# Second expert's weights read during the first tiles, split sums for z, and routing work moved between stages

### What does this kernel compute?

```python
# attention: q, k, v are (4, 8, 576, 64), w_phi is (64, 128)
proj = x @ w_phi; proj -= max|proj|; phi(x) = concat(exp(proj), exp(-proj))
kv = phi(k)^T v;  z = sum(phi(k));  attn = phi(q) kv / (phi(q) z + 1e-6)
# first block: x is (4, 576, 512); U (576, 32), V (32, 576), w_ch1 (512, 2048), w_ch2 (2048, 512)
h = x^T U V;  u = x + h^T;  x = u + relu(u @ w_ch1) @ w_ch2
# second block: 8 experts, w1 (8, 512, 1024), w2 (8, 1024, 512)
logits = x @ w_gate;  local = sigmoid(x @ w_local)
for each batch, along its tokens s:
    fresh = argmax(logits[s]);  e = fresh if s == 0 or local[s] < 0.5 else the e of s - 1
    out[s] = softmax(logits[s])[e] * (relu(x[s] @ w1[e]) @ w2[e])
```

### Which lines change?

Seven things change.

- z: the product of a block-diagonal U (zeros in half of it) with the rows is replaced by products of 64 x 64 parts. Even steps go to one bank and odd steps, with the halves exchanged, to another ("odd"); VectorE copies the odd bank, and two matmuls with the identity add it to the even one ("z").
- The second expert is found in the FFN (`second`, `order`), and the experts are numbered with it second. Its weights are loaded after the first expert's, and split inside tiles 1 and 2 by instructions that stand in the straight code; the loop over tiles loads from the third expert on, and its table has three flags (up now, down later, down now) in place of one.
- Tile 0's first up chunks stand before and between the last transposes' gate parts and logits.
- `h_lo(1, 0)` moves ahead of the gather ids, and tile 1's later up chunks behind the one-hot product.
- The row one-hots of the first half of the tokens are made in FFN block 5 (`slots`, `first_rows`) instead of after it.
- The comparison table of tile sizes is written out per expert (`c_mult_e`).
- SBUF places of the staging buffers change, and a memset of u_pair is gone.

```diff
-        HOOKS = {(3, 11): "pick", (3, 12): "exp", (3, 13): "carry", (4, 0): "own", (4, 1): "count", (4, 7): "rank",
-                 (4, 8): "parts", (4, 10): "rows0", (4, 11): "rows1", (4, 13): "ids"}
+        HOOKS = {(3, 11): "pick", (3, 12): "exp", (3, 13): "carry", (4, 0): "own", (4, 1): "count", (4, 2): "second",
+                 (4, 3): "order", (4, 7): "rank",
+                 (4, 8): "parts", (4, 10): "rows0", (4, 11): "rows1", (4, 13): "ids",
+                 (5, 4): "slots", (5, 6): "first_rows"}
...
+            if b + 1 < NBLK:
+                if f in (6, 7) and (b + 1) * BLK % T == 0:
+                    jobs.append((("odd", "z")[f - 6], (b + 1) * BLK // T, 0))
             if b >= 1 and f == 3 + KC:
                 jobs.append(("logits", b - 1, 0))
...
             for n in range(2 * EP):
-                if n >= 2:
-                    sp.wait_ge(ew_lo, n - 1)
-                load_piece(expert, n, PRE_AT[n % 2])
+                if n == 2 * EP - 1:
+                    sp.wait_ge(ew_lo, 1)
+                load_piece(expert, n, PRE_AT[n])
+            sp.wait_ge(ew_lo, 2)
+            load_piece(second, 1, 1)
             store_x2(NBLK - 1)
+            sp.wait_ge(ew_lo, 3)
+            load_piece(second, 2, 2)
+            sp.wait_ge(ew_lo, 4)
+            load_piece(second, 0, 0)
+            sp.wait_ge(x2_stored, 16 * NBLK)
+            sp.wait_ge(lastT_done, BLK)
+            load_piece(second, 3, 3)
...
             tile_work(0)
-            tile_work(1, False)
+            piece_hi(1, 1, 0)
+            piece_hi(1, 1, 1)
+            h_relu(1, 0)
+            hT(1, 0)
+            h_relu(1, 1)
+            piece_hi(1, 1, 2)
+            hT(1, 1)
             x_hi(2)
+            piece_hi(1, 1, 3)
             tile_work(2)
             act.wait_ge(tables_ready, 1)
-            act.wait_ge(r_pe, 10)
-            prepare(2, 0)
             expert_steps(act, step)
...
-            for c in range(0, C, BLK):
-                cols = slice(c, c + BLK)
-                dve.tensor_tensor(oh_row[:, cols, :], lane[:, :].unsqueeze(1).to_broadcast([P, BLK, P]),
+            for c in range(0, T, BLK):
+                cols = slice(T + c, T + c + BLK)
+                dve.tensor_tensor(oh_row[:, c:c + BLK, :], lane[:, :].unsqueeze(1).to_broadcast([P, BLK, P]),
...
             weigh(0)
+            h_lo(1, 0)
             dve.wait_ge(r_pe, 9)
...
-            h_lo(1, 0)
...
+            piece_lo(1, 1, 0)
             h_lo(1, 1)
...
-            prepare(2, 0)
+            piece_lo(1, 1, 1)
             weigh(2)
+            piece_lo(1, 1, 2)
+            piece_lo(1, 1, 3)
             expert_steps(dve, step)
...
-                if kind == "z":
+                if kind == "odd":
+                    even = side_bank(None, n + 1)
+                    if n > 0:
+                        pe.wait_ge(side_out, n)
...
                     for t in range(T):
-                        mm = pe.matmul(dst[:, 0:DM], u_pair[:, t].rearrange("p a r -> p (a r)"), rows[:, b * T + t, :],
-                                       start=(t == 0), stop=(t == T - 1))
+                        for half, rr in enumerate(HALVES):
+                            to, at = (dst, HALVES[1 - half]) if t % 2 else (even, rr)
+                            zz = pe.matmul(to[at, 0:DM], u_pair[rr, t].rearrange("p a r -> p (a r)"),
+                                           rows[rr, b * T + t, :], start=(t < 2), stop=(t == T - 2))
+                        if t == T - 2:
+                            mm = zz
+                elif kind == "z":
+                    pe.wait_ge(side_out, jobs_before["odd", b, 0])
+                    for at, other in zip(HALVES, HALVES[::-1]):
+                        mm = pe.matmul(dst[at, 0:DM], ident[:, other], z_odd[:, :], start=False, stop=True)
...
             pe.wait_ge(early_known, 1)
+            pe.wait_ge(ew_lo, EP)
+            pe.wait_ge(xT_out, 1)
+            up_part(0, 0, range(1))
             pe.wait_ge(lastT_dve, 1)
             pe.wait_ge(lastT_act, 2)
             gate_parts(bank[:, LAST_BANKS[0]]).then_inc(last_parts, 1)
+            up_part(0, 0, range(1, 2))
             pe.wait_ge(last_parts_out, 1)
             add_up(bank[:, 7]).then_inc(last_logits, 1)
-
-            up_start(0, 0, 0)
+            up_part(0, 0, range(2, KC))
+            up_part(0, 1, range(1))
             to_ends(1)
-            up_rest(0, 0)
+            turn_h(0, 0)
+            up_part(0, 1, range(1, 2))
             to_carry(1)
+            up_part(0, 1, range(2, KC))
             down_start(0, 0, 0)
             to_ranks(1, 6)
             turn_h(0, 1)
             turn_x(1)
             down_part(0, 0, range(2, NEC))
             up_start(1, 0, 0)
-            up_rest(1, 0)
+            up_part(0, 1, range(1))
+            turn_h(1, 0)
             pe.wait_ge(oh_ab_ready, 1)
...
             mm.then_inc(r_pe, 1)
+            up_part(0, 1, range(1, KC))
             down_start(1, 0, 0)
```

More of the change, by code:

```diff
@@ L133, in moe_kernel @@
         least_cum = sb("least_cum", [P, E])
+        c_mult_e = sb("c_mult_e", [P, E, TP])
+        n1 = sb("n1", [P, E])
+        most_n1 = sb("most_n1", [P, 1])
+        pick_b = sb("pick_b", [P, 1])
+        low = sb("low", [P, 1])
+        high = sb("high", [P, 1])
+        delta0 = sb("delta0", [P, E])
+        slot0 = sb("slot0", [P, T])
+        slot0_i = sb("slot0_i", [P, T], I32)
         end_overlay()
@@ L149, in moe_kernel @@
         end_overlay()
-        sb("u_place", [P, T, 2, 2 * RANK])
+        sb("u_place", [P, EARLY_T, T, P], BF16)
+        overlay()
+        late_stage = sb("late_stage", [P, ECH])
+        end_overlay()
         v_hl = sb("v_hl", [4 * RANK, T, P], F32R)
@@ L283, in moe_kernel @@
         rows_flat = rows[:, :, :].rearrange("p c d -> p (c d)")
-        PRE_AT = (5 * DM, 9 * DM)
-        estage = rows[:, :, :].rearrange("p c d -> p (c d)")[:, 0:4 * ECH].rearrange("p (s w) -> p s w", s=4)
+        estage = [rows_flat[:, 4 * DM:4 * DM + ECH], rows_flat[:, 8 * DM:8 * DM + ECH], late_stage[:, :],
+                  rows_flat[:, 12 * DM:12 * DM + ECH]]
+        PRE_AT = (0, 1, 2, 0)
         bank = ctx.enter_context(nc.psum_tensor("bank", [P, 8, 512], F32))
@@ L458, in side_bank @@
         def side_bank(job, n):
-            if job[0] == "uT" and job[1] == 0:
+            if job is not None and job[0] == "uT" and job[1] == 0:
                 return bank[:, (2, 3, 0, 1)[job[2]]]
@@ L539, in _ @@
                 sp.dma_start(stage[:, n, :], w_ch1_rows[:, 0, WCH * n:WCH * n + WCH]).then_inc(wst_loaded[n], 16)
-            sp.wait_ge(u_zero, 1)
             for half in range(2):
-                part, rank = slice(HALF * half, HALF * half + HALF), slice(RANK * half, RANK * half + RANK)
+                part = slice(HALF * half, HALF * half + HALF)
                 for copy in range(2):
-                    sp.dma_start(u_pair[part, :, copy, rank], U.rearrange("(p t) r -> p t r", t=T)).then_inc(uv_loaded, 16)
-                    sp.dma_start(v_raw[2 * RANK * copy + RANK * half:2 * RANK * copy + RANK * half + RANK, :], V)\
+                    sp.dma_start(u_pair[part, :, copy, :], U.rearrange("(p t) r -> p t r", t=T)).then_inc(uv_loaded, 16)
+                    sp.dma_start(v_raw[2 * RANK * half + RANK * copy:2 * RANK * half + RANK * copy + RANK, :], V)\
                       .then_inc(uv_loaded, 16)
@@ L589, in _ @@
             expert = sp.value_load(first_expert[0:1, 0:1], min_val=0, max_val=E - 1)
+            sp.wait_ge(next_known, 1)
+            second = sp.value_load(next_expert[0:1, 0:1], min_val=0, max_val=E - 1)
             for n in range(2 * EP):
[L591 to L600 removed]
+                if n == 2 * EP - 1:
[3 more added lines that the diff above has]
+            load_piece(second, 1, 1)
+            store_x2(NBLK - 1)
+            sp.wait_ge(ew_lo, 3)
[5 more added lines that the diff above has]
+            load_piece(second, 3, 3)
+            sp.wait_ge(tables_ready, 1)
+            with sp.Fori(EARLY_T + 1, TILES) as i:
+                with sp.If((table(sp, TODO, i, 7) & UP) != 0):
                     split = table(sp, ORD, i, E - 1) * (2 * EP)
@@ L669, in spread_v @@
                 for n in range(4):
-                    rank, half = slice(RANK * n, RANK * n + RANK), n % 2
+                    rank, half = slice(RANK * n, RANK * n + RANK), n // 2
                     pool.tensor_copy(v_pair[rank, :, HALF * half:HALF * half + HALF],
@@ L675, in spread_v @@
                 pool.wait_ge(uv_ready, 6)
[L676 to L679, removed]
+                for half in range(2):
+                    low = slice(2 * RANK * half + RANK, 2 * RANK * half + 2 * RANK)
+                    pool.tensor_tensor(v_hl[low, :, :], v_pair[low, :, :], v_hl[low, :, :].bitcast(F32), ALU.subtract)\
+                        .then_inc(uv_ready, 1)
+                    pool.wait_ge(uv_ready, 7 + half)
             for n in range(2):
@@ L820, in step @@
```

(100 more changed lines are left out.)

61 lines of the change are left out of this document (37 added, 24 removed).

### Where does the old version spend its time?

The page is one execution under the profiler, slowest core; times in us unless marked ns, Lnnn a source line. Parts: engine busy times, 40 slices in busy tenths (PEclk is TensorE's granted clock), DMA queues, the critical chain, the costliest instruction groups (busy, mean ns, idle before and its releaser), DMA issues.

```text
span 902.5 us, 18821 instructions
## 1 busy us (share of the span) xinstructions
PE 881.2 (98%) x7070; PEld 765.5 (85%) x7071; DVE 326.0 (36%) x618; ACT 249.8 (28%) x497; POOL 147.1 (16%) x157
## 2 busy tenths in 40 slices
PE   8999999999999999999999999999998999999996
PEld 6999999789998999799898899988776878788875
DVE  4666676431222222113224233112655342342221
ACT  4566666521111111011111101101224332332221
POOL 0211122466000000000000000055131221121112
PEclk9899999999999999999999999999999999999999
DMA  6634442222000000000000001041136151311111
GB/s 135 155 104 122 120 123 78 62 70 71 1 36 1 1 36 1 1 1 36 1 0 36 1 1 48 1 145 46 43 122 239 54 219 35 122 59 35 41 36 41
DMA packets 41883, 55.83 MB, mean 62 GB/s; under 512 B 24944, under 2 KB 25072, under 8 KB 41840
## 3 DMA queue, kind: packets, MB, share of 16 engines
q1 hardware_dynamic: 38160, 44.36, 16.0%
q0 software_dynamic: 3360, 10.49, 3.6%
q10 hardware_dynamic: 320, 0.36, 0.2%
HBM read 45.76 MB, written 9.96 MB: 62 GB/s over the span
## 4 chain that ended last, share of the span: by engine, by line
PE 88%; DVE 3%; issue 2%; DMA 2%; SPq 2%; ACT 1%; ACTq 1%; POOLq 0%; DVEq 0%; POOL 0%
PE bank L1480 22%; PE bank L1482 21%; PE bank L1481 21%; PE bank L1398 7%; PE bank L1414 3%; PE bank L1371 3%; PE bank L1668 2%; PE bank L1527 2%; PE bank L1545 2%; PE bank L1382 1%; DMA rows<-in_moe_w 1%; PE bank L1359 1%; PE bank L1620 1%; ACT W L866 1%; PE bank L1559 1%
## 5 line engine op out<-in xcount | busy, mean ns | idle before, releaser
L993 DVE SCALAR_TENSOR_TENSOR hid_lo<-bank,hid_hi 128x384 fp32r<-128x384 f32 x96 | 53.5, 558 | 311.7 <-ACT hid_hi L841 311.7
L841 ACT ACTIVATE hid_hi<-bank 128x384 fp32r<-128x384 f32 x96 | 47.2, 492 | 363.0 <-PE bank L1482 363.0
L1482 PE MATMUL bank<-uT_hi,W 128*128 128x384 f32 x384 | 129.7, 338 | 0.0
L1480 PE MATMUL bank<-uT_hi,W 128*128 128x384 f32 x384 | 129.4, 337 | 0.3 <-DVE uT_lo L1010 0.3
L1481 PE MATMUL bank<-uT_lo,W 128*128 128x384 f32 x384 | 128.9, 336 | 0.0
L1480 PE MATMUL bank<-W,hid_hi 128*128 128x512 f32 x288 | 117.0, 406 | 0.0
L1482 PE MATMUL bank<-W,hid_lo 128*128 128x512 f32 x288 | 113.3, 393 | 0.0
L1481 PE MATMUL bank<-W,hid_hi 128*128 128x512 f32 x288 | 113.0, 392 | 0.0
L1480 PEld LDWEIGHTS bank<-uT_hi,W 128*128 128x128 f32 x384 | 72.1, 188 | 4.2 <-DVE uT_lo L1010 0.5
L1481 PEld LDWEIGHTS bank<-uT_lo,W 128*128 128x128 f32 x384 | 72.1, 188 | 3.7
L1398 PE MATMUL bank<-vv,kp 64*128 64x65 f32 x1152 | 74.4, 276 | 0.0
(11 more groups left out here) (236 smaller groups left out, 1276.7 us busy)
## 6 DMA issues: line engine op xcount, KB each, us to landing
rows<-in_moe_w SPq DMA_DIRECT2D x16, 1024.0 KB, 5.6
stage<-in_moe_w_ch SPq DMA_DIRECT2D x16, 512.0 KB, 4.1
qk_raw<-in_q SPq DMA_DIRECT2D x32, 144.0 KB, 2.9
vv<-in_v SPq DMA_DIRECT2D x32, 144.0 KB, 3.1
x_rows<-rows SPq DMA_DIRECT2D x6, 768.0 KB, 3.3
qk_raw<-in_k SPq DMA_DIRECT2D x30, 144.0 KB, 2.9
out<-stage,oid_now POOLq DMA_INDIRECT x20, 2.8
qk_raw<-in_k ACTq DMA_DIRECT2D x2, 144.0 KB, 4.5
```

The costliest lines, as they stand in the source:

```text
L841: act.activation(hid_hi[:, n % 2], bank[:, HB[n % 2], 0:TOK], ACT.Relu).then_inc(hid_hi_out, 1)
L993: dve.scalar_tensor_tensor(out=hid_lo[:, n % 2], in0=bank[:, HB[n % 2], 0:TOK], scalar=0.0, in1=hid_hi[:, n % 2].bitcast(F32), op0=ALU.max ...
L1480: pe.matmul(dst, lhs_hi, rhs_hi, start=start, stop=False)
L1482: return pe.matmul(dst, lhs_lo, rhs_hi, start=False, stop=stop)
```

### How long did it take before?

| | |
|---|---|
| median of three runs | 906.2 us |
| the profiled execution's own time | 904.64 us |
| its span | 902.5 us |
| TensorE busy | 881.2 us (98%) |
| VectorE busy | 326.0 us (36%) |
| ScalarE busy | 249.8 us (28%) |
| GpSimd busy | 147.1 us (16%) |
| DMA | 55.83 MB, mean 62 GB/s |

### What was expected?

TensorE was taken to bound the kernel nearly everywhere, so other engines' work counts only through its idle time. 906.2 less 4 (first tiles) less 3.6 (z) plus 0.7 (a wait) gave about 899.3 us, 8 in 10 between 894.5 and 905.

### Faster or slower?

Run time went down by 1.2%.

The changed kernel takes 894.52 us (median of four runs, 892.13 to 895.66) against 906.63 us (four runs, 904.82 to 908.9). The ratio is 0.9882, 95% interval [0.9837, 0.9927], so it is faster by 6.6 to 14.8 us. The forecast was 899.3 us. The profiled execution took 892.13 us with a span of 889.9 us, 12.6 us less than that of before.

What follows compares the result with a forecast made beforehand.

Steps and rivals of the forecast that it cites:

- the two places that the forecast named: The first tiles, net 4 us saved, and z, 3.6 us saved in all before about 0.7 us back for a wait.
- The 1.96 us before a transpose goes because the split of the second expert now lies in tiles 1 and 2.: First tiles: 1.96 us wait, put down to ScalarE late with hrow while splitting the second expert, goes as that work moves.
- About 1 us of new waits in tiles 1 and 2.: Tiles 1 and 2: moving the second expert's split there brings some time back as new waits, about 1 us.
- The 1.40 us before tile 1's down layer goes, with half of the row one-hots made earlier and the low part of h moved forward.: Tile 1: the 1.40 us wait behind VectorE's row one-hots disappears through these two moves.
- Net 4 us in the first tiles.: First tiles: waits removed there, less about 1 us of new waits, save 4 us net.
- Chunks of tile 0 in front of the two waits for gate parts and logits: Before tile 0: matmuls of about 0.23 us fill the 0.78 and 0.67 us waits, so about 1.4 us goes.
- z saves 1.8 us each time, less 0.7 us for a wait.: Both z computations: 8.0 us becomes 5.3 plus about 0.9 for identity matmuls; waiting for the gate parts' copy returns about 0.7.
- The overlap factor of 3: z: quarter-array matmuls overlap about threefold, judged from eight gate-part records taking 0.85 us where one after another gives 2.7.
- No wait from the new steps in the FFN.: FFN: the other added steps are short and cause no wait.
- The rival of a slower kernel: z and second expert: costlier z and late pieces give about 911 us; slower by over 0.5% had chance 0.07.
- The four quarters overlapping only in pairs: Rival's first part, at z: quarters overlap only in pairs, so z costs 0.9 us more each time.
- The second expert's pieces: Rival's second part: pieces land late and hold ScalarE in front of tile 1's relu, for about 8 us in all.

### Why was the prediction right, and where its reasons were not?

The forecast was 899.3 us, 894.5 to 905; measured 894.52 against 906.63. The direction was right, and so were the two places that the forecast named. The gain of 12.1 us was well above the 7 us forecast: the time lies only 0.02 us inside the range, and that it does is luck. Terms were missing from the sum, and a reason behind it was wrong.

**The main cause of the measured outcome** is that the preparation of the next experts' weights no longer makes TensorE wait. It is 4.4 of the 9.5 us that lie, between the two traces, where the change acts (1.94, 0.76, 0.48, 0.60 and 0.60 us at tiles 3, 4, 5, 7 and 12). The rest of the 9.5 is z with 3.15 us and the order of work in tiles 0 and 1 with 1.9; another 3.1 us between the traces come from the granted clock.

For these 4.4 us neither loading ahead nor splitting early was needed. With the second expert's loads and splits put back behind the tile table, in straight code with no table read ahead of them, the changed kernel kept its time (894.14 us) and TensorE waited for no other engine from tile 1 on. Either way takes out what the kernel before waited for: the time that table entries take to be read. There, three reads of 0.7 us stood between the finished table (668.3 us) and the first load (670.72). With two of them taken out, the work of that step written as straight code and so without its flag reads, and nothing else changed, the kernel before made up 2.6 of the 3.2 us of tiles 3 to 5; 1.97 of them are at tile 3, where the load that TensorE in the end waited for landed 1.9 us sooner. With its two flags read ahead of a tile's work rather than behind it, it made up 0.49, 0.58 and 0.57 us at tiles 5, 7 and 12, where the changed kernel gained 0.48, 0.60 and 0.60. About 0.6 us at tile 4 is in neither run.

- **The 1.96 us before a transpose goes because the split of the second expert now lies in tiles 1 and 2.** The wait went, but the reason given is not what it hung on: late loads and splits do without it too. The row named ScalarE, late with hrow (the relu of half a tile's hidden values); the chain behind it was table, three reads, a load of 9.08 us, a split of 1.92 us. The prediction stopped at the engine named.
- **About 1 us of new waits in tiles 1 and 2.** The right mechanism, smaller: 0.51 us in tile 1, before the matmuls that need the low part of h, because VectorE splits a piece of the second expert there. Loading late avoids it and is 0.65 to 0.8 us quicker over the tiles; that much the early split cost.
- **The 1.40 us before tile 1's down layer goes, with half of the row one-hots made earlier and the low part of h moved forward.** It went. The lead over the kernel before grew there by 0.78 us, with the new wait of 0.51, and by 1.29 where the second expert was loaded late and that wait is absent. Which of the two moves ended the 1.40 us no run separates; with both as before it stayed, 1.40 us.
- **Net 4 us in the first tiles.** From the end of the FFN to tile 5 it was 5.1 us (1.12, 0.78, 1.94, 0.76, 0.48). Chunks of tile 0 in front of the two waits for gate parts and logits were put at 1.4 us; they are worth 1.1 to 1.3, as putting tile 0's chunks behind the logits again showed. The 0.74 and 0.18 us for which TensorE waited on VectorE's low part of h, at tiles 4 and 5, were left out of the sum: they are 1.24 of the 5.1 us. The short waits gave about 0.3 us more than their length (0.18 gave 0.48, 0.30 and 0.32 gave 0.60 each), the long ones did not (1.96 gave 1.94, 0.74 gave 0.76); why is not shown.
- **z saves 1.8 us each time, less 0.7 us for a wait.** The term was mis-sized. The overlap factor of 3 came from eight short records; 36 records, 0.444 us each one after another, are 16.0 us and took 4.51, a factor of 3.5. With the identity matmuls (1.08 us for the 0.9 estimated) that is 2.4 us of TensorE's work each time. The gain was 2.06 at the first z and, with a wait of 0.94 us for the copy of the gate parts, 1.09 at the second: 3.15 for the 2.9 forecast. At both places that is some 0.35 us less than these lengths give, and no run shows where it goes. With only two quarters in use z took 7.94 us, so the concurrency is the whole gain. The Trainium skill, "TensorE: Matmul & The Clock Gate", Part 3 ("Measured speedup vs the span model"), gives a speedup of 3.07 for four tiles of 32 rows side by side in the row direction at 512 columns; by it, as an estimate, z's 36 records would take 5.2 us. The trace has 4.51 for four quarters, and the measurement decides.
- **No wait from the new steps in the FFN.** Right: from the second z to the last hidden chunk the lead only moved from 6.25 to 6.30 us, with a 1.35 us one-hot on VectorE among the steps.
- **Missed altogether: tiles 7 and 12.** Two gains of 0.60 us lie behind waits of only 0.30 and 0.32 us. The diff showed it: two flag reads per step had become one, ahead of the tile's work. The prediction took the later tiles as unchanged.
- **Not in the forecast: 3.1 us from the clock.** The kernel before had a stretch (40 to 50 us) at a mean granted clock of 0.66 in its trace and the changed kernel none. It does not belong to one of the two kernels: with its second expert in straight code the kernel before had no such stretch and reached z at 168.09 us, 0.3 us after the changed kernel, and the changed kernel with late loads had one and reached z at 170.53. Whether the change makes such drops rarer is open. On one chip seven runs of the kernel before had a mean granted clock of 0.9934, and ten runs of four variants of the changed kernel 0.9968. As an estimate from these, 0.3% of 900 us is some 3 us, and the gain of 12.1 us in the measured times is 2.6 more than 9.5. No run tested what sets this.

The rival of a slower kernel had two parts. The four quarters overlapping only in pairs would indeed have cost what it said (7.94 us and the identity matmuls), but four overlap. The second expert's pieces did not land late: ScalarE waited for no load before any of its four splits. And 911 us is not what the rival's terms give: 8 us on top of the forecast is 907.3, and on top of the time before 914.2.

### What carries over to other kernels?

When a wait names an engine, follow the chain past it to the last thing that could not start sooner. Here it was not the engine's work but a serial string of register reads ahead of a DMA and ahead of a split. Writing the first round of the loop out as straight code, and reading flags before the work that does not depend on them, gave in two separate runs 3.8 of the 4.4 us that the changed kernel gained from tile 2 on (tile 5 counted once); they were not run together. The small matmuls of z paid only when consecutive ones used different quarters of the array: alternate row halves and column halves, and count what the merge costs.

### What did the hardware show that was not expected?

- A read of a table entry into a register of the DMA queue costs 0.7 us from one to the next (they start at 668.52, 669.28 and 669.95), more than the 0.37 us in which the DMA itself is issued. The Trainium skill, "Advanced Engine Details and Errata", "Control Flow Timing", puts a compare-and-branch at about 108 ns; no row here times one alone, but with 0.7 us per read the reads, not the branches, fill the 2.4 us.
- Two loads of 1 MB issued 0.6 us apart: the second lands after 9.08 us (8.95 in the kernel before with straight code), while the median from issue to landing of the kernel's 16 loads of this size is 5.6 us. Work that waits for the second piece has to reckon with the pair.
- The granted clock fell below 1.00 for some microseconds in the first 60 us of some profiled executions (a mean of 0.66 over 40 to 50 us in three of the eight traces, one of them of a variant of the changed kernel; 0.74 or 0.83 over 10 to 20 us in three) and in three traces not at all. The 10 us before the drop of the kernel before had TensorE busy for 8.62 us; with 8.42 us and 8.82 us in the same stretch, two other executions had no drop. Over all traces the start of z lies between 167.33 and 173.29 us, and the kernel before spread from 900.03 to 909.9 us over seven runs on one chip. The changes of 1 to 3 us here could only be read from traces, station by station.
